# Score rounds of a decayed linear-attention kernel stream 128 query columns per matmul instead of 64

### What does this kernel compute?

```python
# q, k, v, alpha: (4, 8, 768, 48), float32
for t in range(S):
    state = alpha[:, :, t, :, None] * state + np.einsum('bhd,bhe->bhde', k[:, :, t], v[:, :, t])
    y[:, :, t] = np.einsum('bhd,bhde->bhe', q[:, :, t], state)
# then: soft MoE over y (8 experts, 4 slots each), then x @ w_in, elu, @ w_out
```

### What does the change do?

Each score matmul takes the columns of four neighbouring chunks (128) in place of two (64), in the last round of two (64) in place of one (32). At a pair's end there are fewer chunks left, and the matmul is as much shorter. The surplus lands in PSUM columns that the following matmuls of the same partitions write again before anyone reads them. The number of matmuls, the stationary tiles, the waits and the work of all other engines stay as they are.

```diff
-            def score_round(at, keys, queries, L, odd, done, m=C, chunks=2):
+            def score_round(at, keys, queries, L, odd, done, m=C, chunks=4):
 ...
-                score_round(R5_AT, K[par], Q[par], 32, 1, r_late, HALF, 1)
+                score_round(R5_AT, K[par], Q[par], 32, 1, r_late, HALF, 2)
```

### What did one profiled run look like?

The page is one execution under the profiler, slowest core; times in us unless marked ns, Lnnn a source line. Parts: engine busy times, 40 slices in busy tenths (PEclk is TensorE's granted clock), DMA queues, the critical chain, the costliest instruction groups (busy, mean ns, idle before and its releaser), DMA issues.

```text
span 576.0 us, 21752 instructions
## 1 busy us (share of the span) xinstructions
PE 492.6 (86%) x9380; PEld 440.5 (76%) x9380; DVE 409.5 (71%) x703; ACT 228.7 (40%) x445; POOL 48.1 (8%) x98
## 2 busy tenths in 40 slices
PE   3678887788758797777869998999999999999996
PEld 2677777678657786676732347999999999999996
DVE  5777777677877878785453339977787687877773
ACT  1023333323332324234630247654454454544541
POOL 1102222012222111220000000000000000000000
PEclk9995656765695758777797999999999999999999
DMA  5434445432444534342699970000010010100101
GB/s 130 115 74 108 117 124 123 112 81 71 107 122 122 121 93 103 92 103 59 231 361 374 396 253 2 1 32 25 1 55 0 0 55 0 56 0 0 55 1 55
DMA packets 50051, 56.54 MB, mean 98 GB/s; under 512 B 28336, under 2 KB 41904, under 8 KB 49584
## 3 DMA queue, kind: packets, MB, share of 16 engines
q1 hardware_dynamic: 49968, 55.29, 32.7%
HBM read 50.56 MB, written 4.72 MB: 96 GB/s over the span
## 4 chain that ended last, share of the span: by engine, by line
PE 72%; issue 19%; DVE 5%; POOL 1%; ACT 1%; DMA 1%; SPq 0%; POOLq 0%; DVEq 0%
PE ps L363 17%; PE ps L650 12%; PE ps L651 12%; PE ps L652 12%; PE ps L633 4%; PE ps L419 3%; PE ps L449 2%; PE ps L574 2%; PE ps L430 2%; PE ps L463 2%; DVE sc L887 2%; PE ps L595 2%; PE ps L558 1%; POOL T L1226 1%; DVE Q L867 1%
## 5 line engine op out<-in xcount | busy, mean ns | idle before, releaser
L363 PE MATMUL ps<-Q,K 48*64 48x64 f32 (+2 forms) x3840 | 103.2, 268 | 33.9 <-DVE Q L867 15.0
L650 PE MATMUL ps<-whi,ghi 128*128 128x384 f32 x384 | 129.1, 336 | 2.2 <-DVE glo L1163 2.2
L651 PE MATMUL ps<-wlo,ghi 128*128 128x384 f32 x384 | 129.0, 336 | 0.0
L652 PE MATMUL ps<-whi,glo 128*128 128x384 f32 x384 | 128.3, 334 | 0.0
L363 PEld LDWEIGHTS ps<-Q,K 48*64 48x64 f32 (+1 forms) x3840 | 92.1, 179 | 44.7 <-issue 21.8
L887 DVE COPY_PREDICATED sc<-mask_sb,ps 128x384 f32<-128x384 int32 x96 | 74.9, 796 | 47.3 <-PE ps L363 39.9
L824 ACT ACTIVATE e_sb<-ps 128x512 f32<-128x512 f32 x96 | 57.5, 600 | 87.5 <-PE ps L633 87.4
L650 PEld LDWEIGHTS ps<-whi,ghi 128*128 128x128 f32 x384 | 72.1, 188 | 3.6 <-issue 3.4
L651 PEld LDWEIGHTS ps<-wlo,ghi 128*128 128x128 f32 x384 | 72.0, 188 | 3.6
L652 PEld LDWEIGHTS ps<-whi,glo 128*128 128x128 f32 x384 | 72.1, 188 | 0.0
L1151 DVE SCALAR_TENSOR_TENSOR g_sb<-ps,e_sb 128x512 f32<-128x512 f32 x96 | 66.4, 692 | 3.3
(11 more groups left out here) (114 smaller groups left out, 530.9 us busy)
## 6 DMA issues: line engine op xcount, KB each, us to landing
w1a<-in_moe_w SPq DMA_DIRECT2D x16, 512.0 KB, 5.0
al<-in_alpha SPq DMA_DIRECT2D x32, 144.0 KB, 3.2
qr<-in_q SPq DMA_DIRECT2D x32, 144.0 KB, 3.5
kr<-in_k SPq DMA_DIRECT2D x32, 144.0 KB, 3.3
v_sb<-in_v SPq DMA_DIRECT2D x64, 72.0 KB
w2a<-in_moe_w SPq DMA_DIRECT2D x4, 1152.0 KB, 13.6
w2b<-in_moe_w SPq DMA_DIRECT2D x3, 1536.0 KB, 14.2
out_y<-o_sb SPq DMA_DIRECT2D x6, 768.0 KB, 3.5
```

Source lines behind the costliest of these rows:

```text
L363: mm = pe.matmul(ps[p * C:p * C + m, bank + h, x:x + n * HALF], keys[h * HB:h * HB + D, c * C:c * C + m], halves(queries, h, c, L, n)[:, : ...
L650: pe.matmul(ps[:, a, 0:DM], g_h, whi[:, f, :], start=(f == 0), stop=False)
L651: pe.matmul(ps[:, a, 0:DM], g_h, wlo[:, f, :], start=False, stop=False)
L652: mm = pe.matmul(ps[:, a, 0:DM], g_l, whi[:, f, :], start=False, stop=(f == FT - 1))
```

### What were the times without the change?

| What | Value |
|---|---|
| Time, median of 3 runs | 575.32 us (575.04 to 577.08) |
| Profiled execution: its own time / its span | 578.14 us / 576.0 us |
| TensorE (PE) busy | 492.6 us, 86% |
| VectorE (DVE) busy | 409.5 us, 71% |
| ScalarE (ACT) busy | 228.7 us, 40% |
| Mean granted TensorE clock over the span | 0.855 of full speed |

### What was expected?

TensorE was taken to set the attention's pace, its clock deciding how much: at about 0.92, some 16.2 us per pair, 0.3 us more than now, 5 us over 16 pairs, the rest unchanged, giving 581 us, range 560 to 604 us.

### What happened to the run time?

Run time went up by 2.4%.

The kernel after took 590.96 us (median of 4 executions, 588.62 to 594.10); the kernel before took 576.2 us in the same session (median of 4, 575.04 to 587.55). The ratio is 1.0238 with a 95% interval of 1.0182 to 1.0295: slower by 2.4%.

A forecast was written before the change was run, and what follows sets the result against it.

The forecast's parts named there:

- The price of a round: Score rounds on TensorE: 128 columns need 1.34 us at full clock, 2.7 us at half; six rounds grow 0.45 us each.
- The last round: Last score round of a pair: grows by about 0.1 us, within 2.8 us per pair at full clock.
- That TensorE's clock would rise and pay a part: Attention: denser streaming and shorter gaps hold the clock up longer; about 0.92 likeliest, some 16.2 us per pair.
- its 17.2: Attention: about 17.2 us per pair if the mean clock is 0.83.
- The sum: Attention pair: time without added columns plus 0.72 of their cost; some 16.2 us, 0.3 us more than now.
- The share of the price that counts: Attention: 72% of the chain of waits is TensorE, so 0.72 of the added column time is counted.
- The strongest way to the other side: Attention: clock full throughout, 16 pairs save 0.7 us each, kernel near 564 us; faster by over 0.5%: chance 0.31.

### Why was the prediction right?

The forecast was slower, 581 us in a range of 560 to 604; the kernel took 590.96 us, 2.4% slower. The main cause is the one that was forecast: the surplus columns lengthen every score round on TensorE by more than the higher clock gives back over the whole kernel. In the traces the score rounds took 191.0 us of TensorE in place of 148.3, 42.7 us more; the other matmuls of the attention took 10.0 us less by the higher clock (79.3 in place of 89.3), TensorE stood idle for 20.2 us less, and the profiled execution grew by 11.7 us (42.7 - 10.0 - 20.2 = 12.5; small overlaps and the rest of the kernel make the difference).

**The price of a round.** The prediction took the rate of a matmul of 384 columns, 336 ns, divided by the four quarters of the array that stream together, and got 0.45 us more per round at full clock and 1.1 us at half. Measured are 0.50 us more from start to start at full clock (0.73 to 1.23 us), and 1.04 us more in length at half (1.55 to 2.58, and 1.54 to 2.61 in the start-up). The rate is right within 5%, also beyond: for up to 192 columns, 149 on average, it gives 48 x 149 x 0.875 / 4 = 1.57 us a round, and in that trace two rounds start 1.62 us apart (209.72 to 211.34 us). That the 0.45 us came out so near is partly luck: it is 1.34 us, for 128 columns, less 0.89 us, which is the length of a round and not the distance between two starts. With the 112 columns that are streamed on average and the 0.73 us from start to start, the same rate gives 1.18 - 0.73 = 0.45 us again; the two slips cancel. The last round grew by 0.24 us at full clock, not 0.1.

**That TensorE's clock would rise and pay a part.** Right in kind, too hopeful in size. Between 60 and 260 us the mean granted clock was 0.68 before and 0.87 after; 0.92 was taken as likeliest. The prediction gave a pair 13.2 us at full clock and 3.9 us more at half, added 2.8 us for the columns at full clock or 7 us at half, and counted 0.72 of that. With 0.87 (0.26 of the time at half) this makes 13.2 + 0.26 x 3.9 = 14.2 us without the columns, and 0.72 x (0.74 x 2.8 + 0.26 x 7) = 2.8 us for them: 17.0 us a pair in place of 15.9, 593 us in all. (For a clock of 0.83 the same terms give 17.6 us and not its 17.2.) That this is within 3 us of the measurement is partly luck. The state scan, by which VectorE carries a pair's state through its chunks, runs once per pair, and in the traces the first and the last of the 16 lie 244.3 us apart before and 251.3 us after: only 0.47 us more for each of the 15 pairs between them, in a stretch that took 247.6 us, 3.3 us more, in another execution with nearly the same columns as before. The sum was too high for these pairs, and what it left out made up for that.

**The share of the price that counts.** The 0.72 is TensorE's share of the chain of waits over the whole kernel, and more than half of it are the matmuls behind the attention. The lines of the attention alone make up 26% of the span of the kernel before, some 150 us of the attention's 265, or 0.57 (an estimate from rounded shares). With 0.57 the same formula gives 16.4 us a pair, 0.5 us more than 15.9, which is close to the 0.47 us of the traces.

**What the sum left out.** The other part is the start-up, which the prediction did not treat apart. Until the first state scan nearly all rounds of the kernel before ran at the length of half clock, 1.5 us; after, eight of thirteen did, 2.4 to 2.6 us, although the clock came up earlier there (rounds of 1.4 us from 28 us on). That scan started at 37.4 us before and 43.9 us after; the last one starts 13.5 us later than before, so 6.5 us of them are there ahead of the first. With 128 columns in the first two pairs alone the kernel took 0.96% longer than before (0.56 to 1.35%), so this loss is not made up later. With 128 columns in the other fourteen alone the ratio was 1.0014 (0.9960 to 1.0067), from 4 of 12 widely spread executions; over all 12 the median was 1.0% higher. So about 1% is shown to be the start-up's; how much of the rest is the other pairs' is not settled, beyond that they do not gain more than 0.4%.

**The strongest way to the other side.** That the clock would be full through all of the attention, and the kernel end near 564 us, did not come true: at 112 columns on average 0.87 was granted, and even at 149 only 0.90. With 96 columns (88 on average) the clock was 0.89 and the kernel still 0.91% slower. What the clock is worth was seen with 64 columns and filler matmuls beside them: at 0.79 the rounds took 19.1 us less of TensorE and the other attention matmuls 14.5 us less, but the filler itself took 41.2 us, and the kernel was 1.15% slower. In every way that was tried the activity cost at least what the clock returned.

**That it is the columns.** With up to 192 of them the kernel took 605.65 us, 5.65% slower than before, at nearly the same clock as with 128 (0.90 and 0.87) and with the same last round. VectorE's picks took 796 ns each in the kernels with 64, 128 and 192 columns, so what is written more into PSUM did not slow the reader. With 32 columns, no surplus at all, the kernel took 0.46% longer than with 64 and the clock was lower (0.62 as recorded, about 0.55 by the lengths of the rounds). At 64 the columns cost nothing yet: at full clock 61 of them need 48 x 61 x 0.875 / 4 = 640 ns by the prediction's rate, and a round issues in 730 ns anyway.

### What carries over to other kernels?

Surplus streaming that is meant to hold TensorE's clock up is free only as far as it hides under another floor of the same instructions. Here that ended somewhere between 61 and 88 columns on average, and beyond it each step was slower although the clock rose from 0.68 to 0.89. Before adding such work, read two durations of the same group from the trace, at half and at full clock, and price the added columns at both, with the start-up, where the clock was low for most of the rounds and 6.5 us were lost here, as a term of its own. Take the share of the critical chain from the stage that changes, and not from the whole kernel: here that was 0.57, by estimate, and not 0.72.

### What did the runs show of the hardware that was not expected?

The recorded clock is not to be trusted at the start of the program. In the kernel before, this window shows 1.00 while each of its rounds lasts 1.5 us, the length that rounds elsewhere have at 0.50:

```profile
20.00:25.00 5.00, 4.55 (x165) 4.37 (x164) 4.18 (x9) 0.00 (x0) 0.00 (x0) 1.00 0.13 33
```

In the kernel with 32 columns the record stands at 1.00 up to 86 us, again over rounds of 1.5 us. The Trainium skill warns of such records: its page "TensorE: Matmul & The Clock Gate", in "Seeing it yourself", says that the clock events in traces have been observed to be unreliable on trn2. The rounds of these windows agree with it; durations of like instructions are the surer reading.

Small tiles in the four quarters of the array start close together: 48 score instructions start within 0.73 us at full clock, 15 ns each. The same page of the Trainium skill, in "Wait — 56ns, not 53.3ns?", puts the least distance between the starts of two matmuls at about 25 ns, however few columns. Here the measurement differs, and decides for tiles that lie in different quarters, of which that section does not speak.

The clock does not follow the added columns evenly: about 0.55 (0.62 as recorded), 0.68, 0.89, 0.87 and 0.90 in the middle of the attention for 32, 61, 88, 112 and 149 columns on average, in one trace each. Most of the rise beyond 61 columns came with the first 27.
